# First attention of a fused kernel with a running maximum, and the first network's linear part made from the turned point weights

## What was changed

The first 16 tiles (`NA` = 4 chunks) get a maximum of their own, taken while later tiles are still being turned; their exponentials, sums and products with the tokens use it. The other chunks use the maximum over all. The results of the first part are scaled by `fall`, the exponential of the difference of the two maxima, when both are put together. The linear part is no longer made from turned and scaled input weights (`w_in_transposes`, `with_alpha` in four parts, `linear_gain`): 16 small products of the input weights with the turned points go to one bank, are multiplied by `alpha` in one operation, and 16 products with `w_out` in four groups, put together by `sel`, give `lin`. The two `head_copy` go from VectorE to ScalarE. The first six tiles are loaded one by one instead of two, the loads of `w_in2` and `w_out2` wait for the exponentials, and six matmuls on constants stand at the start. The rest of the diff is names, sizes and semaphores.

```diff
     HEAD = 2
+    ALONE = 6
+    NA = 4
     FILL = {0: 2, 1: 3, 2: 4, 3: 5, 5: 6, NP: 7}
...
-            return 0 if t == 0 else 1 if t == 1 else NF // 2 + 1 if t == NF else t // 2 + 1
+            return t if t < ALONE else ALONE + (t - ALONE) // 2
...
         def _(sp):
-            for t in range(2):
+            for t in range(ALONE):
                 sp.dma_start(x_nat[:, t * J:(t + 1) * J, :].rearrange("p j c -> p (j c)"), x_tok[:, t, :]
                              ).then_inc(x_in[t], 16)
-            for t in range(2, NF, 2):
+            for t in range(ALONE, NF, 2):
                 sp.dma_start(x_nat[:, t * J:(t + 2) * J, :].rearrange("p (t j) c -> p t (j c)", j=J),
...
             sp.dma_start(wo1[:], w_out.rearrange("(b p) c -> p b c", b=FB)).then_inc(wo1_in, 16)
+            sp.wait_ge(s1_exp, NC)
             sp.dma_start(wi2[:], w_in2).then_inc(wi2_in, 16)
...
+            def turn_max(r):
+                pe.wait_ge(max_set, r + 1)
+                wait(pe, neg_max_set, r)
+                pe.transpose(y2_ps[0:1, 0:128], group_max[:, r:r + 1], ident[:]).then_inc(max_tr, 1)
+            def spread_max(r):
+                pe.wait_ge(max_row_set, r + 1)
+                for g in range(G):
+                    mm = pe.matmul(y2_ps[M * g:M * (g + 1), 128:129], max_row[:], ones[0:1, 0:1], start=True, stop=True)
+                mm.then_inc(max_mm, 1)
+            def h_sums(c):
+                pe.wait_ge(exp_turned, c + 1)
+                t0, n = chunk(c)
+                r = 0 if c < NA else 1
+                for t in range(t0, t0 + n):
+                    for j in range(blocks_of(t)):
+                        mm = pe.matmul(h_bank(r)[M * j:M * (j + 1), 0:C], scores[0:rows(t), t * J + j, :],
+                                       x_nat[0:rows(t), t * J + j, :], start=(t == r * NA * CH),
+                                       stop=(t == NA * CH - 1 if r == 0 else t == NT - 1 if j < J_LAST else t == NF - 1),
+                                       skip_group_check=True)
+                if c in (NA - 1, NC - 1):
+                    mm.then_inc(h_sum_mm, 1)
             for t in range(NT):
                 x_transposes(t)
+                if t == 1:
+                    pe.wait_ge(alpha_in, 16)
+                    pe.transpose(y2_ps[:, 0:FB], alpha_rows[:], ident[0:FB, 0:FB]).then_inc(alpha_tr, 1)
                 if t >= CH and t % CH == 1:
                     first_scores(t // CH - 1)
+                if t == NA * CH + 5:
+                    turn_max(0)
+                if t == NA * CH + 6:
+                    spread_max(0)
             first_scores(NC - 2)
             first_scores(NC - 1)
-            def w_in_transposes(n):
+            h_sums(0)
+            turn_max(1)
+            h_sums(1)
+            spread_max(1)
+            for c in range(2, NC):
+                h_sums(c)
+            pe.wait_ge(sel_sum_set, 1)
+            pe.matmul(u_ps[:, 3, 0:M], ones[:], sel_sum[:], start=True, stop=True).then_inc(sum_mm, 1)
+            for r in range(2):
+                pe.wait_ge(h_blocks_set, r + 1)
+                mm = pe.matmul(u_ps[:, 2, 0:M], h_blocks[:, r], sel[:, 0], start=(r == 0), stop=(r == 1))
+            mm.then_inc(h_mm, 1)
+            def turned_weights():
+                pe.wait_ge(wi1_in, 16)
+                for b in range(FB):
+                    mm = pe.matmul(y2_ps[:, M * b:M * (b + 1)], wi1[:, 128 * b:128 * (b + 1)], h_t[:, 0, :],
+                                   start=True, stop=True, skip_group_check=True)
+                mm.then_inc(hwt_mm, 1)
+            def linear_parts():
+                pe.wait_ge(wo1_in, 16)
+                pe.wait_ge(hw_alpha_set, 1)
+                for k in range(FB // G):
+                    for g in range(G):
+                        mm = pe.matmul(y2_ps[M * g:M * (g + 1), 0:C], hw_alpha[:, G * k + g, :], wo1[:, G * k + g, :],
+                                       start=(k == 0), stop=(k == FB // G - 1), skip_group_check=True)
+                mm.then_inc(part_mm, 1)
+            def linear_part():
+                pe.wait_ge(part_set, 1)
+                pe.matmul(y2_ps[:, 0:C], sel.rearrange("p r m -> p (r m)"), lin_part[:], start=True, stop=True
+                          ).then_inc(lin_mm, 1)
+            def point_weights(n):
                 if n == 0:
                     pe.wait_ge(wi1_in, 16)
-                for k in range(4):
-                    b = 4 * n + k
-                    tr = pe.transpose(wi_bank(n)[:, k * C:(k + 1) * C], wi1[:, 128 * b:128 * (b + 1)], ident[:])
-                tr.then_inc(wi_tr, 1)
-            def linear_gain(lo, hi):
-                if lo == 0:
-                    pe.wait_ge(wo1_in, 16)
-                    pe.wait_ge(neg_max_set, 1)
-                pe.wait_ge(wi_alpha_set, lo // QB + 1)
-                for b in range(lo, hi):
-                    mm = pe.matmul(y2_ps[:, 0:C], wi_alpha[:, b], wo1[:, b, :], start=(b == 0), stop=(b == FB - 1))
-                mm.then_inc(gain_mm, 1)
-            w_in_transposes(0)
-            w_in_transposes(1)
-            pe.wait_ge(max_set, 1)
-            pe.transpose(y2_ps[0:1, 0:128], group_max[:], ident[:]).then_inc(max_tr, 1)
-            w_in_transposes(2)
-            pe.wait_ge(max_row_set, 1)
-            for g in range(G):
-                mm = pe.matmul(y2_ps[M * g:M * (g + 1), 128:129], max_row[:], ones[0:1, 0:1], start=True, stop=True)
-            mm.then_inc(max_mm, 1)
-            w_in_transposes(3)
-            linear_gain(0, QB)
-            pe.wait_ge(ind_sb, 1)
-            for c in range(NC):
-                pe.wait_ge(exp_turned, c + 1)
-                t0, n = chunk(c)
-                for t in range(t0, t0 + n):
-                    for j in range(blocks_of(t)):
-                        mm = pe.matmul(y1_ps[M * j:M * (j + 1), 0:C], scores[0:rows(t), t * J + j, :],
-                                       x_nat[0:rows(t), t * J + j, :], start=(t == 0),
-                                       stop=(t == NT - 1 if j < J_LAST else t == NF - 1), skip_group_check=True)
-            mm.then_inc(h_sum_mm, 1)
-            pe.wait_ge(sel_sum_set, 1)
-            pe.matmul(u_ps[:, 3, 0:M], ones[:], sel_sum[:], start=True, stop=True).then_inc(sum_mm, 1)
-            linear_gain(QB, QB + 2)
-            pe.wait_ge(h_blocks_set, 1)
-            pe.matmul(u_ps[:, 2, 0:M], h_blocks[:], sel[:, 0], start=True, stop=True).then_inc(h_mm, 1)
-            linear_gain(QB + 2, 2 * QB)
-            def point_weights(n):
-                pe.wait_ge(wi_alpha_set, 2)
                 if n == 3:
...
             transpose_a(0)
-            linear_gain(2 * QB, 3 * QB)
+            turned_weights()
...
                     mm.then_inc(t_mm, 1)
-                if s == 0:
-                    linear_gain(3 * QB, FB)
                 if s in FILL and s != NP:
                     second_scores(FILL[s])
+                if s == 1:
+                    linear_parts()
                 if s == 2:
...
                     e = scores[0:k, blocks, :].rearrange("p b m -> p (b m)")
-                    act.activation(e, s1_bank(c)[0:k, 0:wide] if c >= NC - 2 else e, ACT.Exp, bias=neg_max[0:k], scale=SCALE, accum_out=chunk_sum[0:k, c:c + 1]
+                    r = 0 if c < NA else 1
+                    act.activation(e, s1_bank(c)[0:k, 0:wide] if c >= NC - 2 else e, ACT.Exp, bias=neg_max[0:k, r:r + 1],
+                                   scale=SCALE, accum_out=chunk_sum[0:k, c:c + 1]
                                    ).then_inc(s1_exp, 1)
...
             def w_in2_hi(n):
+                act.wait_ge(wi2_in, 16)
                 act.activation(wi2_hi[:, QB * n:QB * (n + 1)],
...
             def w_out2_hi(n):
+                act.wait_ge(wo2_in, 16)
                 act.activation(wo2_hi[:, QB * n:QB * (n + 1)],
...
             act.wait_ge(neg_max_set, 1)
-            for c in range(NC):
+            for c in range(NA):
                 first_exp(c)
-            act.wait_ge(h_sum_mm, 1)
-            act.copy(h_blocks[:], y1_ps[:, 0:C]).then_inc(h_blocks_set, 1)
+            act.wait_ge(neg_max_set, 2)
+            act.activation(fall[:], neg_max[:, 0:1], ACT.Exp, bias=neg_max[:, 1:2], scale=-1.0).then_inc(fall_set, 1)
+            for c in range(NA, NC):
+                first_exp(c)
+            act.wait_ge(fall_set, 1)
+            for r in range(2):
+                act.wait_ge(h_sum_mm, r + 1)
+                act.activation(h_blocks[:, r], h_bank(r)[:, 0:C], ACT.Identity, scale=fall[:] if r == 0 else 1.0
+                               ).then_inc(h_blocks_set, 1)
...
             second_exp(0)
+            def head_copy(t):
+                act.wait_ge(at_tr, t + 1)
+                act.activation(a_t[:, t, :], at_bank(t), ACT.Copy).then_inc(at_sb, 1)
             for n in range(4):
                 point_weights_hi(n)
-            act.wait_ge(wi2_in, 16)
-            act.wait_ge(wo2_in, 16)
+            head_copy(0)
...
                     if s == 1:
```

(101 more changed lines are left out.)

## What the kernel has to compute

```python
def attn(x, inducing):            # x 1 x 12480 x 128, inducing 32 x 128 (m = 32 points)
    def mab(q, kv):
        s = scale * (q @ kv.T); s = s - s.max(-1); a = exp(s)
        a /= a.sum(-1) + 1e-09
        return a @ kv
    h = mab(inducing, x)          # first attention: points look at all tokens
    return mab(x, h)              # second attention: tokens look at the 32 points
def moe(x):                       # w_in 128 x 2048, w_out 2048 x 128
    h = x @ w_in
    return (maximum(h, 0) + alpha * minimum(h, 0)) @ w_out
def moe2(x):
    h = x @ w_in2
    return (h * cos(h)) @ w_out2
out = moe2(moe(attn(x, inducing)))
```

## The kernel as it stood

| | before |
|---|---|
| median of 3 runs | 963.77 us (963.67 to 964.42) |
| the profiled execution's own time | 963.45 us |
| its span in the profile | 961.7 us |
| TensorE busy | 943.5 us (98%) |
| VectorE busy | 783.0 us (81%) |
| ScalarE busy | 792.4 us (82%) |
| GpSimd busy | 522.2 us (54%) |
| TensorE busy, 25 to 30, 30 to 35 us | 4.60 and 4.22 of 5 us |
| TensorE busy, 100 to 130 us | 30.00 of 30 us |
| granted TensorE clock, in every one of these stretches | 1.00 |

### Its profile

The page is one execution under the profiler, slowest core; times in us unless marked ns, Lnnn a source line. Parts: engine busy times, 40 slices in busy tenths (PEclk is TensorE's granted clock), DMA queues, the critical chain, the costliest instruction groups (busy, mean ns, idle before and its releaser), DMA issues.

```text
span 961.7 us, 14111 instructions
## 1 busy us (share of the span) xinstructions
PE 943.5 (98%) x4524; PEld 772.2 (80%) x4524; DVE 783.0 (81%) x784; ACT 792.4 (82%) x884; POOL 522.2 (54%) x276
## 2 busy tenths in 40 slices
PE   7999999999999999999999999999999999999996
PEld 5667888888888888888888888888888888888885
DVE  5787888888888788888888788888788888888775
ACT  4368888888888888888888888888888888888885
POOL 0546565555555555555555555555555555555564
PEclk9999999999999999999999999999999999999999
DMA  9300001001001001001001001001001001000000
GB/s 336 109 0 12 12 13 23 12 12 22 11 11 22 12 11 22 11 11 22 11 11 22 11 11 22 10 12 22 10 12 22 8 14 22 8 15 16 1 12 16
DMA packets 73835, 23.24 MB, mean 24 GB/s; under 512 B 58048, under 2 KB 69456, under 8 KB 73552
## 3 DMA queue, kind: packets, MB, share of 16 engines
q1 hardware_dynamic: 73728, 22.87, 9.4%
q10 hardware_dynamic: 80, 0.02, 0.0%
HBM read 10.61 MB, written 6.39 MB: 18 GB/s over the span
## 4 chain that ended last, share of the span: by engine, by line
PE 93%; DVE 3%; ACT 2%; issue 1%; POOL 1%; DMA 1%; SPq 0%; DVEq 0%; ACTq 0%
PE y_ps L409 18%; PE y_ps L404 18%; PE y_ps L405 18%; PE u_ps L404 9%; PE u_ps L409 9%; PE u_ps L405 9%; PE t_ps L579 9%; DVE relu_lo L924 1%; PE u_ps L434 1%; PE u_ps L422 1%; PE y_ps L480 1%; DMA x_nat<-in_x 1%; PE y_ps L599 1%; PE t_ps L422 0%; ACT angle L704 0%
## 5 line engine op out<-in xcount | busy, mean ns | idle before, releaser
L1062 POOL TENSOR_TENSOR gate_lo<-gate,gate_hi 128x1024 fp32r<-128x1024 f32 (+1 forms) x199 | 468.3, 2353 | 386.6 <-ACT gate_hi L730 386.6
L949 DVE SCALAR_TENSOR_TENSOR gate<-u_ps,angle 128x1024 f32<-128x1024 f32 (+1 forms) x197 | 237.9, 1208 | 84.5 <-ACT angle L704 84.4
L710 ACT ACTIVATE turns<-u_ps 128x1024 int32<-128x1024 f32 (+1 forms) x198 | 200.4, 1012 | 123.6 <-PE u_ps L409 122.3
L907 DVE SCALAR_TENSOR_TENSOR angle<-turns,u_ps 128x1024 f32<-128x1024 int32 (+1 forms) x198 | 236.9, 1196 | 62.5 <-ACT turns L710 60.5
L924 DVE SCALAR_TENSOR_TENSOR relu_lo<-t_ps,relu_hi 128x1024 fp32r<-128x1024 f32 (+1 forms) x195 | 231.8, 1189 | 1.8 <-ACT relu_hi L716 1.7
L704 ACT ACTIVATE angle<-angle 128x1024 f32<-128x1024 f32 (+1 forms) x200 | 207.4, 1037 | 1.0 <-DVE angle L907 0.8
L730 ACT ACTIVATE gate_hi<-gate 128x1024 fp32r<-128x1024 f32 (+1 forms) x199 | 207.0, 1040 | 1.2 <-DVE gate L949 1.1
L716 ACT ACTIVATE relu_hi<-t_ps 128x1024 fp32r<-128x1024 f32 (+1 forms) x195 | 194.6, 998 | 2.6 <-PE t_ps L579 2.5
L404 PE MATMUL y_ps<-relu_hi,wo_hi 128*128 128x512 f32 (+1 forms) x402 | 154.4, 385 | 0.0
L404 PE MATMUL y_ps<-gate_hi,wo_hi 128*128 128x512 f32 (+1 forms) x398 | 153.3, 386 | 0.9 <-DVE out_stage L897 0.9
L405 PE MATMUL y_ps<-relu_hi,wo_lo 128*128 128x512 f32 (+1 forms) x402 | 154.0, 384 | 0.0
(11 more groups left out here) (146 smaller groups left out, 762.4 us busy)
## 6 DMA issues: line engine op xcount, KB each, us to landing
out<-out_stage SPq DMA_DIRECT2D x96, 64.0 KB, 2.2
x_nat<-in_x SPq DMA_DIRECT2D x11, 512.0 KB, 8.7
a_t<-a_turned SPq DMA_DIRECT2D x352, 16.0 KB, 1.8
wi<-in_moe_w_in SPq DMA_DIRECT2D x2, 1024.0 KB, 14.7
x_nat<-in_x SPq DMA_DIRECT2D x2, 256.0 KB, 2.8
a_t<-a_turned SPq DMA_DIRECT2D x12, 8.0 KB, 1.8
x_nat<-in_x SPq DMA_DIRECT2D x1, 96.0 KB, 10.8
out<-out_stage SPq DMA_DIRECT2D x4, 24.0 KB, 1.9
```

The lines of the kernel that those rows point to most:

```text
L710: act.activation(turns[:, c.ring, :, 0:c.width()], u_banks(c), ACT.Identity, bias=0.25).then_inc(turns_set, 1)
L907: dve.scalar_tensor_tensor(out=angle[:, c.ring, :, 0:wide], in0=turns[:, c.ring, :, 0:wide], scalar=0.25, in1=u_banks(c), op0=ALU.subtract ...
L949: dve.scalar_tensor_tensor(out=gate_of(e), in0=u_banks(e), scalar=TWO_PI, in1=angle[:, e.ring, :, 0:e.width()], op0=ALU.mult, op1=ALU.mult ...
L1062: pool.tensor_tensor(lo[:, 0:n], gate_of(g)[:, 0:n], hi[:, 0:n], ALU.subtract).then_inc(gate_lo_set, 1)
```

## A guess before measuring

The first 45 us were taken as bound by GpSimd's unchanged weight rounds, then TensorE's turned-point matmuls; the steady stage stays TensorE's. -2.4 + 1.7 = -0.7, and a little for earlier first tiles, gave 962.8 us, range 960.8 to 964.6.

## Measured

The edit hardly moved the run time (+0.16%).

The changed kernel took 965.49 us (median of 18 executions, 964.37 to 968.03), the one before 964.12 us beside it (18 executions): a ratio of 1.0016, 95% interval 1.0009 to 1.0023. The change made the kernel slower by about 1.5 us.

A forecast was written before the change was run, and what follows sets the result against it.

The forecast's parts named there:

- weights for GpSimd land sooner: Loads: the later loads now wait for the exponentials, so GpSimd's weights may land 1.3 us sooner, which no row shows.
- GpSimd's first subtraction of the second attention: GpSimd, behind three unchanged rounds of split weights: keeps 1.1 of 4.5 us; with sooner weights it starts 2.4 us earlier.
- the run ahead of the first point product: TensorE: 16 turned-point matmuls, 32 loads, take 3.4 us where 1.1 us stood, so the first point product is 2.3 later.
- from the subtraction to the first relu_lo: TensorE and VectorE: 2.3 us later from the run; with the a_t copy gone and VectorE's slack of 0.4, 1.7 later.
- first relu_lo against before: VectorE's first relu_lo, at 45.43 us before: -2.4 from the subtraction and +1.7 from the run sum to -0.7 us.
- alpha's multiplication against the second a_t copy: VectorE: gains a multiplication of 0.7 us and loses the second a_t copy of 0.7 us.
- the prediction's step from 2.3 to 1.7: TensorE's 2.3 us delay becomes 1.7 as the 0.69 us a_t copy leaves VectorE, whose own slack is 0.4 us.
- GpSimd holds back the gain: Sums of exponentials end some 4.5 us earlier, near 31.4; GpSimd's three rounds, ending at 37.45, let 1.1 us through.
- The 3.4 us that the prediction gave for weight transposes: TensorE ahead of the turned points: the change takes off 3.4 us of weight transposes, and the gain matmuls.
- the slower case: Weights land no sooner and turned-point matmuls cost 0.15 us per load: -1.1 + 3.1 = +2.0, 965.8 us.

## Review

### Why the prediction was wrong

**The outcome.** 962.8 us was predicted, about 1 us below the time before, with 960.8 to 964.6 as the range. The kernel became slower by 0.16%, 965.49 us beside 964.12.

**The main cause.** The linear part's new run of 16 small matmuls of the input weights with the turned points costs more on TensorE than the whole rest of the change brings. It is 32 passes of 32 columns, each with a 128 x 128 weight load of its own. With full clock it took 3.66 us; in the profiled execution the granted clock fell to 0.50 in its middle and it took 4.93 us, and what followed ran at half speed until about 49.3 us. With the run cut to 4 matmuls of 1.06 us in all, which leaves out the products of 12 of the 16 feature blocks, and nothing else changed, the kernel took 962.19 us, 0.24% less than the one before beside it (interval 0.15 to 0.34), its span was 3.8 us shorter than the changed kernel's, and its mean granted clock was 0.998 or more in all ten executions.

**How the sum went, step by step.** The point products open the steps of the pipeline; in each step VectorE makes one `relu_lo`, the part of the relu that rounding leaves. `a_t` are the turned weights of the second attention; their two copies stood on VectorE before and stand on ScalarE now. The transposes are those that turn them.

| step | predicted us | measured us in the profile |
|---|---|---|
| weights for GpSimd land sooner | -1.3 | -0.21 (28.06 to 27.85) |
| GpSimd's first subtraction of the second attention | -2.4 | -1.42 (38.58 to 37.16) |
| the run ahead of the first point product | 3.4 long | 4.93 long; 3.66 with full clock |
| from the subtraction to the first relu_lo | +1.7 | +3.33 (6.85 to 10.18); +1.59 (8.44) with full clock |
| first relu_lo against before | -0.7 | +1.91 (45.43 to 47.34) |
| alpha's multiplication against the second a_t copy | 0 | +0.6 |
| end | -0.7 | +2.5 in the profile, +1.4 by the medians |

**The steps that failed.** Between -0.7 and +2.5 us lie 3.2 us. The largest part is a term that the prediction did not have, the half clock: 1.74 us at the first relu_lo (47.34 us, against 45.60 with the clock held by five matmuls of constants in the idle time ahead). The weights' landing, put at 1.3 us without a row, makes 1.0, and the trade of two VectorE operations, put at nothing, 0.6. The run's delay at full clock was forecast well, 1.7 against 1.59, though the prediction's step from 2.3 to 1.7 is not worked out (2.3 less its slack of 0.4 is 1.9). So the change would not have gained with the clock held either: the profile with the clock at 1.00 has a span 0.7 us above the one before.

**Right: GpSimd holds back the gain.** It was predicted that the sums of exponentials would end about 4.5 us earlier and that GpSimd's three rounds of split weights would eat most of it. The sums ended 3.5 us earlier (32.43 against 35.90), and the subtraction gained 1.42. The missing 1 us cost nothing: the maximum that the subtraction needs was ready at 34.90 us, and GpSimd began it only at 37.16, behind its third round. (The 3.4 us that the prediction gave for weight transposes does not match the trace before, which has 2.35 us for them and 2.45 for the gain matmuls ahead of the points; the sum does not use it.)

**Wrong: the landing.** The prediction let the weights land 1.3 us sooner because two later loads now wait; no row had shown that, and they landed 0.21 us sooner. They stand in the same queue behind all of the tokens' loads, and those ended no sooner: the last landed near 21.0 us before and 21.2 after. Nor was it the later loads that held the weights back: with these gone, the DMA engines' share was down to 0.25 between 26 and 27 us (0.97 before), and the weights still landed only at 27.85. What set that time stays open.

**Wrong: the half clock.** The run's 3.4 us came from eight loads of 0.86 us at full clock, and 3.66 us was measured where the clock held. The prediction didn't ask whether the clock would hold, since it had been 1.00 throughout the stretches before. Of 18 executions 11 had a mean granted clock of 0.996 or less, and their median is 1.9 us above the kernel before; that of the other seven 0.6 us. With the idle gap ahead of the transposes filled by matmuls of constants, the profiled clock stayed at 1.00 and the span was 962.4 us instead of 964.2. The Trainium skill, "TensorE: Matmul & The Clock Gate", Part 1, describes a clock that is full or half by how busy the array has been; the trace agrees on the two levels, 2.4 and 1.2 GHz (1.00 and 0.50), but here the clock fell while the profile shows TensorE busy throughout (5.00 of 5 us from 40 to 45 us). What exactly brings it down isn't settled: it fell with the run straight behind other products (no idle time from 38.09 us to the fall near 41.8), and with the short run behind a gap of 1.66 us it held. Every kernel whose clock fell in its trace holds the whole run. Whether the gap bears on how often isn't shown: 3 of 10 executions were low with it filled, 11 of 18 with it, too few to tell apart.

**Wrong: two copies against one multiplication.** The multiplication by alpha (0.68 us on VectorE) was set against the second a_t copy that leaves VectorE. The first cost 0.6 us between the first and second relu_lo; with the multiplication put ahead of the first relu_lo, that distance went back from 3.67 to 3.07 us. The second gave nothing: from the second relu_lo to the eleventh it was 27.77 us with the copy on VectorE and 27.75 without it. The seventh did come 1.03 us sooner behind the second (15.14 us against 16.17), but the eighth waited 1.84 us for ScalarE's relu_hi, which stood behind an exponential that GpSimd had released late. With the clock held these 0.6 us are nearly all that is left of the loss: 0.7 us of span.

**Near by luck: the slower case.** The prediction also gave a slower case (weights no sooner, 0.15 us per load, 965.8 us), and 965.49 us were measured. 4.90 us for 32 loads are 0.153 us each, but only since the clock fell; at full clock it was 0.11 us, and the 0.6 us of the multiplication are not in that case.

**What also fell.** Moving the run behind the first product was expected to give back the loss. It made the kernel slower still, 968.52 us beside 965.01 for the kernel before (ratio 1.0033): the run then took 5.64 us, and TensorE's next scores of the second attention and the second point product waited for it.

### What to carry to other kernels

Count small matmuls by their weight loads, and ask whether the granted clock will hold under them: here 32 passes in one run cost 3.66 us at full clock and 4.5 to 6.2 us where the clock fell in the middle, and the work that followed paid too. Work that is moved behind a join lands on the critical path if the join's successor stands in the same queue; here 16 matmuls moved behind the turned points stood ahead of the first product. And an earlier result is worth only what the next engine in line, by its program order, can take up: 3.5 us at the sums of exponentials became 1.4 at GpSimd's subtraction.

### What was not expected of the hardware

The clock can fall within a stretch in which the profile shows TensorE busy all the time (5.00 of 5 us from 40 to 45 us), and whether it does seems to differ between executions of one kernel: 11 of 18 had a mean granted clock of 0.993 to 0.996, as the profiled one, seven 0.997 or 0.998.

With GpSimd's subtraction put ahead of its third round of split weights, VectorE's cast of 128 x 256 f32 ran beside a GpSimd operation on two tensors: it took 1.32 us, 0.29 us without one, and ended 0.14 us after it. The changed kernel shows another such pair: VectorE's `sel_sum`, 0.25 us before, took 0.74 us from 31.34 us and ended 0.03 us after GpSimd's `wo_prod`, which also reads two tensors (a profile's times of GpSimd are rough). The Trainium skill, "GPSIMD Engine Reference", 1. Specifications, says that GpSimd's SBUF interfaces are shared with VectorE and names VectorE's two-port modes and its instructions with two SBUF inputs as where they collide; the trace agrees that these operations held each other up, but no row shows in which mode VectorE's ran. So taking GpSimd's weights out of the way of the subtraction put them in the way of the cast: of the 1.70 us by which the subtraction came sooner, the transposes behind the cast kept 0.26.
